# A down product in three passes, a second buffer for one tile's hidden layer, and routing steps in another order

**Profile.** One profiled execution on the slowest core, in us unless ns is written; L12 is line 12 of the kernel. 1 busy time (PEld: TensorE's weight loads), 2 busy tenths in 40 slices (PEclk: granted clock), 3 DMA queues, 4 the chain that ended last, 5 costly groups with the idle time before them and its releaser, 6 DMA issues.

```text
span 237.1 us, 5941 instructions
## 1 busy us (share of the span) xinstructions
PE 220.7 (93%) x2285; PEld 176.4 (74%) x2286; DVE 166.9 (70%) x348; ACT 121.8 (51%) x212; POOL 67.0 (28%) x77
## 2 busy tenths in 40 slices
PE   4998979899999999999999999999998999999970
PEld 1566868688887888879788689988887867566640
DVE  5499997979979889986888869967784931322130
ACT  2221758857959667347157528666666333434210
POOL 1043080240232420250011535324451344321011
PEclk9999997999999999999999999999999999999997
DMA  5999619799998770079811787997225011010000
GB/s 166 281 254 342 177 17 387 218 308 384 254 376 255 227 261 3 5 196 397 335 43 41 207 274 249 338 326 254 69 34 222 28 40 41 28 39 3 8 28 24
DMA packets 12840, 42.30 MB, mean 178 GB/s; under 512 B 2181, under 2 KB 4288, under 8 KB 12812
## 3 DMA queue, kind: packets, MB, share of 16 engines
q1 hardware_dynamic: 10812, 37.40, 48.5%
q0 software_dynamic: 1824, 4.35, 5.4%
q10 hardware_dynamic: 176, 0.17, 0.3%
HBM read 38.37 MB, written 4.98 MB: 183 GB/s over the span
## 4 chain that ended last, share of the span: by engine, by line
PE 63%; DVE 16%; DMA 9%; issue 6%; ACT 3%; POOL 0%; DVEq 0%; POOLq 0%; ACTq 0%
PE psU L1217 17%; PE psO L1029 8%; DMA out<-rows,srcid 8%; PE psS L1192 6%; PE psO L1178 5%; PE psS L1178 5%; PE psS L999 3%; PE psU L879 2%; PE psU L1083 2%; DVE hidT L1406 2%; PE psU L1009 2%; PE psM L940 2%; PE psA L983 1%; PE psO L1200 1%; PE psA L985 1%
## 5 line engine op out<-in xcount | busy, mean ns | idle before, releaser
L1217 PE MATMUL psU<-W,hidT 128*128 128x320 f16 (+1 forms) x384 | 55.1, 299 | 1.2 <-DVE hidT L1757 0.7
L1217 PEld LDWEIGHTS psU<-W,hidT 128*128 128x128 f16 x384 | 37.1, 98 | 15.7 <-DVE hidT L1757 1.0
L589 POOL DMA_INDIRECT out<-rows,srcid x11 | 17.9, 1629 | 54.2 <-ACT rows L807 53.9
L1029 PE MATMUL psO<-W,hidT 128*128 128x82 f32 x192 | 26.0, 277 | 2.4 <-DVE hidT L1406 1.3
L1029 PEld LDWEIGHTS psO<-W,hidT 128*128 128x128 f32 x192 | 23.7, 191 | 5.1 <-DVE hidT L1406 3.0
L711 ACT ACTIVATE hid<-psA 128x512 f32<-128x512 f32 x24 | 14.2, 591 | 19.4 <-PE psA L985 19.3
L1178 PE MATMUL psO<-xT,W 128*128 128x128 f16 x384 | 22.9, 219 | 0.0
L1178 PEld LDWEIGHTS psO<-xT,W 128*128 128x128 f16 x384 | 21.9, 98 | 0.4
L541 POOL TENSOR_TENSOR W<-W 128x640 f32<-128x640 f32 x5 | 6.3, 1262 | 47.2 <-DVE W L1700 34.1
L1738 DVE SCALAR_TENSOR_TENSOR W<-stage,W 128x1024 f16<-128x1024 f32 (+2 forms) x14 | 18.6, 1331 | 0.3 <-ACT W L645 0.3
L645 ACT ACTIVATE W<-stage 128x1024 f16<-128x1024 f32 (+1 forms) x14 | 16.0, 1144 | 4.3 <-DMA stage<-in_w 4.1
(11 more groups left out here) (255 smaller groups left out, 429.7 us busy)
## 6 DMA issues: line engine op xcount, KB each, us to landing
stage<-in_w SPq DMA_DIRECT2D x11, 640.0 KB, 6.1
W<-in_w SPq DMA_DIRECT2D x10, 512.0 KB, 7.0
W<-in_qk SPq DMA_DIRECT2D x12, 416.0 KB
W<-in_kvo SPq DMA_DIRECT2D x5, 968.0 KB, 7.9
stage<-in_w SPq DMA_DIRECT2D x9, 512.0 KB, 6.7
W<-in_w SPq DMA_DIRECT2D x4, 640.0 KB, 7.2
rows<-in_w SPq DMA_DIRECT2D x5, 512.0 KB
x_rows<-rows SPq DMA_DIRECT2D x12, 192.0 KB, 7.7
```

The source lines that it names most:

```text
L589: pool.indirect_dma_start(out[:, :], bass.IndirectOffsetOnAxis(ap=rows_of, axis=0), ybuf, None, bounds_check=TOK - 1, oob_is_err=False).th ...
L1029: last = mm(psO[:, j % 2, h * V:(h + wide) * V], prob[j % 2][:, h], values, start=True, stop=True)
L1217: last = mm(psU[:, 0:DM], h[:, k * P:(k + 1) * P], w, start=(k == 0 and n == 0), stop=(k == FC - 1 and n == 2))
```

**Timings so far.**

| what | before |
|---|---|
| median of 3 runs | 240.79 us (240.48 to 245.85) |
| the profiled execution's own time | 239.13 us |
| its span | 237.1 us |
| TensorE busy | 220.7 us (93%) |
| TensorE weight loads (overlap) | 176.4 us (74%) |
| VectorE busy | 166.9 us (70%) |
| ScalarE busy | 121.8 us (51%) |
| GpSimd busy | 67.0 us (28%) |
| granted TensorE clock, mean of the span | 0.986 |
| granted clock from 36 to 38 us, from 38 to 40 us | 0.50, 0.67 |
| VectorE busy from 45 to 60 us | 13.22 of 15 us |

**Reference program.**

```python
# attention: B, H, S, D = 2, 8, 768, 40, for each t
m_new = maximum(f + m, i)
C = exp(f + m - m_new) * C + exp(i - m_new) * v k^T
n = exp(f + m - m_new) * n + exp(i - m_new) * k
y = sigmoid(o) * (C q) / maximum(abs(n . q), 1)
# experts: x is (B, S, 320), E = 8, F = 1024
e = argmax(x @ w_gate) if s == 0 or sigmoid(x @ w_local) < 0.5 else e_of_token_before
p = softmax(x @ w_gate)
out = p[e] * (relu(x @ w1[e]) @ w2[e])
```

**Modification.** The down product is made in three passes over the hidden layer: all of high by high, then high by low, then low by high. It waits for the high half alone before the first pass and for the low half before the third; a new semaphore `s_yh` tells when the high half has been read, and the next tile's high half waits for that. Tile 3 has its own buffer for both halves, in the place of a later expert's W1, and its down product comes directly before tile 4's up product, without the six fillers; some late weight pieces move accordingly. The gate computation of tiles 0 to 3 is cut in two (`norms_of`, `gates_of`), and the second part comes behind tile 0's routing steps. In the attention, `weigh(0)` stands inside `make_x`, the second chunk's `own_part(2)` ahead of `factors(2, NC)`, tile 0's transposes ahead of the last logits, and some weight splits later. The filler count at the start of the experts goes from 4 to 1.

```diff
-GAP = dict(tile=4, second=6, last=5)
+GAP = dict(tile=1, last=5)
...
+        hidden2 = W1[:, LAST_E + 1].rearrange("p k f -> p (k f)")
...
+        def halves_of(t):
+
+            if isinstance(t, int) and t == LAST_E - 1:
+                return hidden2[:, 0:F], hidden2[:, F:2 * F]
+            return hh, hl
...
             def first_hidden_high(t):
 
                 act.wait_ge(s_h, t + 1)
-                wait_if(act, s_y, t)
-                nc.scalar.activation(hh, hidden_of(t)[:].rearrange("p a n -> p (a n)"), ACT.Relu).then_inc(s_hh, 1)
+                if t != LAST_E - 1:
+                    wait_if(act, s_yh, t)
+                    wait_if(act, s_hk, t)
+                nc.scalar.activation(halves_of(t)[0], hidden_of(t)[:].rearrange("p a n -> p (a n)"), ACT.Relu).then_inc(s_hh, 1)
...
             highs(20)
+            first_hidden_high(3)
             highs(21)
+            result(2)
+            tile_high(4)
             highs(22)
-            tile_high(4)
-            first_hidden_high(3)
-            result(2)
             highs(23)
...
+                own_part(2)
                 if c == 1:
                     pe.wait_ge(s_lg, 1)
                     factors(2, NC)
-                own_part(2)
...
+                if c == NC - 1:
+                    tile_transposes(0)
                 if c > 0:
                     fill(3, FILL[c][4])
                     logits(2 * (c - 1) + 1)
-                if c == NC - 1:
-                    tile_transposes(0)
...
             def down(t, e, halves=False, between={}):
-                pe.wait_ge(s_hk, t + 1)
+                hi, lo = halves_of(t)
+
+                def products(h, part, k):
+                    w = (W2[:, e, k, part] if isinstance(e, int)
+                         else W2[:, bass.ds(e, 1), k, part].rearrange("p a f -> p (a f)"))
+                    return mm(psU[:, 0:DM], h[:, k * P:(k + 1) * P], w,
+                              start=(h is hi and part == 0 and k == 0), stop=(h is lo and k == FC - 1))
+
+                pe.wait_ge(s_hh, t + 1)
                 wait_if(pe, s_yk, t)
...
+                for k in range(FC):
+                    if halves and k == FC // 2:
+                        pe.wait_ge(s_hh, t + 2)
+                    if k in between:
+                        between[k]()
+                    products(hi, 0, k)
                 if isinstance(t, int):
                     lows_done(pe, PIECES * (home(t) + 1 if t < FIXED else E))
                 for k in range(FC):
+                    last = products(hi, 1, k)
+                last.then_inc(s_yh, 1)
+                pe.wait_ge(s_hk, t + 1)
+                for k in range(FC):
                     if halves and k == FC // 2:
                         pe.wait_ge(s_hk, t + 2)
-                    if k in between:
-                        between[k]()
-                    for n, (h, part) in enumerate(((hh, 0), (hh, 1), (hl, 0))):
...
+                    last = products(lo, 0, k)
                 last.then_inc(s_y, 1)
...
-            first_up(0, {4: lambda: tile_transposes(1), 5: lambda: last_transposes(0), 7: lambda: last_transposes(1)})
+            first_up(0, {3: lambda: tile_transposes(1), 5: lambda: last_transposes(0), 6: lambda: last_transposes(1)})
...
-            down(0, 0, between={1: codes, 5: ranks})
-            first_up(2, {1: early_gates})
+            down(0, 0, between={1: codes})
+            first_up(2, {0: ranks, 2: early_gates})
...
             tile_transposes(4)
-            idle(psM[:], GAP["second"])
-            first_up(4)
-            tile_transposes(5)
             down(3, 3)
-            rest_of_slots()
+            first_up(4, {2: lambda: tile_transposes(5)})
             for t in range(LAST_E, FIXED):
...
+                if t == LAST_E:
+                    rest_of_slots()
                 tile_transposes(t + 2)
                 down(t, home(t))
...
-                    split_low(0)
                     keep_logits(0)
+                    split_low(0)
...
-                make_x(c - 1)
+                make_x(c - 1, weigh)
                 keep_logits(2 * (c - 1) - 1)
-                weigh(0)
                 weigh(1)
...
-                    split_low(piece - 1)
                     combine(1)
...
                 vv.tensor_tensor(hn, hn, rd[:, :, None].to_broadcast([P, BH, D]), ALU.mult).then_inc(s_hn, 1)
+                if between is not None:
+                    between(0)
...
             first_hidden_low(0)
             route_fill()
+            tile_low(2)
+            early_gates()
+            route_codes()
             early_slot_gates()
-            route_codes()
-            tile_low(2)
+            split_low(17)
             make_scale(NC - 1)
-            split_low(17)
             first_hidden_low(1)
```

More of the change, by code:

```diff
@@ L64 @@
 WIDE_LOGITS = 9
-GAP = dict(tile=4, second=6, last=5)
+LATE_HIGHS = {4: ((24, 25), (26,)), 5: ((27, 28), (29,)), 6: ((30, 31), ()), 7: ((32, 33, 34), ()), 8: ((35, 36, 37), ()),
+              9: ((38, 39), ()), 10: ((), ())}
+GAP = dict(tile=1, last=5)
 BIG = 2.0 ** 30
@@ L69 @@
 G_L0, G_B0, G_L1, G_A1, G_B1, G_L, G_A, G_B, G_EG = 5, 12, 16, 18, 19, 23, 25, 26, 27
-R1_KEY, R1_SUB, R1_KEPT, R1_OHB, R1_HOT, R1_SRC, R1_END = 8, 9, 12, 17, 28, 41, 44
+R1_KEY, R1_SUB, R1_KEPT, R1_OHB, R1_HOT, R1_SRC, R1_END = 8, 9, 12, 17, 28, 34, 44
 R_KEY, R_SUB, R_CODE, R_OHB, R_HOT, R_SRC, R_REST, ROUTE_STEPS = 10, 11, 14, 19, 46, 48, 67, 73
@@ L290, in build @@
         s_hh, s_xeh = sem("hidden_highs_kept"), sem("tile_highs_kept")
+        s_yh = sem("high_products_done")
         s_cb, s_tab = sem("bf16_consts_loaded"), sem("router_weights_loaded")
@@ L791, in hidden_high @@
                 act.wait_ge(s_ht, t + 1)
-                act.wait_ge(s_y, t)
+                act.wait_ge(s_yh, t)
+                act.wait_ge(s_hk, t)
                 nc.scalar.copy(hh, psO[:].rearrange("p a n -> p (a n)")).then_inc(s_hh, 1)
@@ L848, in _ @@
                 result(t - 1)
-                ahead = 24 + 3 * (t - LAST_E)
-                highs(*range(ahead, min(ahead + 2, 40)))
+                highs(*LATE_HIGHS[t][0])
                 tile_high(t + 2)
-                highs(*range(ahead + 2, min(ahead + 3, 40)))
+                highs(*LATE_HIGHS[t][1])
             first_hidden_high(FIXED - 1)
@@ L1204, in down @@
             def down(t, e, halves=False, between={}):
-                pe.wait_ge(s_hk, t + 1)
-                wait_if(pe, s_yk, t)
+                hi, lo = halves_of(t)
[5 more added lines that the diff above has]
+                pe.wait_ge(s_hh, t + 1)
+                wait_if(pe, s_yk, t)
+                if isinstance(t, int):
+                    pe.wait_ge(s_wh, PIECES * (home(t) + 1 if t < FIXED else E))
+                for k in range(FC):
[4 more added lines that the diff above has]
+                    products(hi, 0, k)
                 if isinstance(t, int):
@@ L1469, in step @@
                     scale_old(1)
+                    keep_logits(0)
                     split_low(0)
-                    keep_logits(0)
                     weigh(3)
@@ L1506, in step @@
                     early_slots()
+                    weigh(2)
                     make_scale(c - 1)
-                    weigh(2)
-                    early_gates()
+                    early_norms()
                     early_sources()
                     combine(0)
+                    scale_old(1)
                     keep_logits(2 * (c - 1))
-                    scale_old(1)
                     weigh(3)
                     split_low(piece - 2)
-                    split_low(piece - 1)
                     combine(1)
@@ L1593, in carry, with norms_of @@
                                       ALU.is_equal))
-            def gates_of(step, w, n, split):
+            def norms_of(step, w, n):
                 step(vv.tensor_reduce(w["sum"], by_token(w["exl"], n), AX.X, ALU.add))
@@ L1601, in gates_of @@
                                              op0=ALU.mult, op1=ALU.mult))
+            def gates_of(step, w, n, split):
                 step(vv.tensor_tensor(turned(w["pe"], n), by_token(w["exl"], n), turned(w["ohb"], n), ALU.mult))
@@ L1660, in early_sources, with early_norms @@
                 assert r1_steps[0] == R1_SRC
+            def early_norms():
+                dve.wait_ge(s_ra1, 1)
+                norms_of(early, r1, N1)
             def early_gates():
-                dve.wait_ge(s_ra1, 1)
                 gates_of(early, r1, N1, parts1)
@@ L1678, in tile_low, with make_x @@
                 vv.tensor_tensor(l, ps[:, 0:KC * P], h, ALU.subtract).then_inc(s_xte, 1)
-            def make_x(c):
+            def make_x(c, between=None):
                 dve.wait_ge(s_oc, NQ * (c + 1))
@@ L1756, in first_hidden_low @@
                 dve.wait_ge(s_hh, t + 1)
-                vv.scalar_tensor_tensor(out=hl, in0=hidden_of(t)[:].rearrange("p a n -> p (a n)"), scalar=0.0, in1=hh,
+                if t != LAST_E - 1:
```

(18 more changed lines are left out.)

**Predicted.** TensorE, busy for 220.7 of 237.1 us, was taken to bound the kernel. The terms 1.6 + 0.8 + 1.2 + 1.1 - 0.3 = 4.4 us gave 236.4 us, range 233.8 to 239.6.

**Outcome.** New time over old: 1.0077, so slower.

| what | before | after |
|---|---|---|
| median of 37 runs each | 240.58 us | 242.09 us |
| ratio, with its 95% interval | | 1.0077 (1.0051 to 1.0102) |
| the profiled execution's own time | 239.13 us | 240.04 us |
| its span | 237.1 us | 238.1 us |
| TensorE busy | 220.7 us | 217.8 us |

The changed kernel is slower by 0.8%, where 1.8% faster was forecast. Some executions of every kernel here have a lower mean clock and take up to 255 us; the ratios leave them out.

A forecast was written before the change was run, and what follows sets the result against it.

The forecast's parts named there:

- TensorE will wait nearly 2 us there, so I count nothing for the fillers: Expert part, before tile 3's down product: a wait of nearly 2 us for tile 2's result offsets six fillers' 1.46 us.
- The half-clock stretch: Behind the new wait for the scatter: named only in the way to end slower, with no time in the sum.
- Its own slow case: VectorE absorbs the attention gains, the scatter wait grows to 3 us and brings a half-clock stretch: 242.5 us.
- The attention, counted at 3.6 us: Attention part: 1.6 us in the second chunk, 0.8 for the decay multiply, 1.2 in the last chunk.
- The second chunk: Attention: product ahead of the factor transposes and earlier logits copy remove a 1.2 us wait, perhaps some half clock: 1.6 us.
- The last chunk: Attention's end: 0.94 us of logits moved behind tile 0's transposes, a weight split put off; experts start about 1.2 us sooner.
- The decay multiply inside the making of x: Attention: takes most of the 1.3 us of own-product waits, counted at 0.8 us.
- the earlier code and rank steps: Expert part, inside tile 0's down product: these steps come earlier in it, 0.3 us lost.
- The low halves: Expert part: starting down products on the high halves removes waits of 0.7 and 0.4 us, counted at 1.1 us.

**Why the prediction was wrong.**

**The main cause.** Tile 3's down product was put directly behind tile 2's. Both write the one bank `psU`, so the second can start only when ScalarE has taken tile 2's result out of it; that result goes into the one output buffer `ybuf`, so it needs the scatter of tile 1's result to have landed. TensorE waited 3.20 us there, and the product behind the wait took 5.02 us instead of 3.42. Put alone into the kernel before, this part made it slower by 1.46% (0.84% to 2.08%), about 3.5 us, with a wait of 2.95 us that tile 2's result ended; its trace shows some 2.4 us. With the old place given back to that product, the changed kernel measured 0.9935 (0.9898 to 0.9972) and 0.9963 (0.9913 to 1.0014) of the kernel before instead of 1.0077. So the rest of the change gains about half a per cent at best, and this part costs more than that.

**The step that failed: "TensorE will wait nearly 2 us there, so I count nothing for the fillers".** The mechanism was named rightly and sized wrongly, twice.

- *The wait.* Nearly 2 us comes out when tile 2's result goes 0.9 us earlier, for which the prediction gave no reason, and TensorE arrives no earlier: in the kernel before, the transposes ahead of that place end at 133.27 us and tile 2's result is out at 135.94, 2.7 us later, which less 0.9 is 1.8. But TensorE arrived 0.80 us earlier, and the result started only 0.37 us earlier (135.04 instead of 135.41): 2.7 + 0.8 - 0.4 = 3.1, and the wait was 3.20 us. The same prediction counted 3.6 us of gains for TensorE up to that place, so by its own terms the wait was too short. Tile 1's result did move, from 126.72 to 125.25 us; tile 2's didn't follow, because of GpSimd's order: tile 1's scatter stands behind tile 4's gather, and that one waits for the source ids that VectorE makes for all tokens. The kernel before shows the same on GpSimd:

```profile
129.16 1.04 POOL L573 DMA_INDIRECT hid<-x_rows,srcid  x1 [5.84 <-DVE srcid L1859]
130.50 1.24 POOL L589 DMA_INDIRECT out<-rows,srcid  x1 [0.31 <-issue]
```

  Tile 1's result was ready at 127.24 us there and its scatter went out at 130.50; after the change it was ready at 125.78 and went out at 129.81, 0.7 us earlier, as much as the gather ahead of it (128.47 instead of 129.16). The ready scatter stood 4.0 us on GpSimd behind that gather and the gather's wait. The Trainium skill says on the page "DMA: Bandwidth & Descriptors", section "Anatomy of one DMA — SWDGE (gpsimd) path", that DMA engines don't wait on semaphores: any wait happens on the issuing sequencer before dispatch. The trace agrees: those 4.0 us passed before the scatter was issued.
- *The clock.* The half-clock stretch was kept for the unlikely side and left out of the sum. Behind the 3.20 us of idling the granted clock was 0.50 and the product took 5.02 us instead of 3.42: 1.6 us. With the wait filled by 15 multiplies nobody needs, the product took 3.42 us at a clock of 1.00 and the profiled span was 236.1 us instead of 238.1; 0.4 of these 2.0 us stood before that place already.

Together 3.2 + 1.6 us, less the 1.46 us of fillers saved: 3.3 us lost, which is what the two timelines show between tile 4's transposes (0.80 us ahead) and its down product (2.53 us behind). The forecast had 0 there. Its own slow case, a wait of 3 us with a half-clock stretch behind it and VectorE taking back the gains of the attention, was put at 242.5 us; 242.09 came.

**The scatter wasn't the whole of the wait.** With the scatter issued ahead of the gather, the kernel measured 0.9942 (0.9897 to 0.9987) of the kernel before, and tile 2's result went out at 132.27 us, but TensorE then waited 2.63 us for the gather of tile 4. Both transfers are needed within the same 2 us, and GpSimd issues them one after the other; in the traces either order leaves one late. With tile 4's transposes put behind the product as well, so that it didn't need the gather, the kernel measured 0.9957 (0.9910 to 1.0003), no better than with the scatter alone. Before the change, the up product of tile 4 and six fillers stood in this place and covered the scatter.

**The attention, counted at 3.6 us (1.6 + 0.8 + 1.2): 1.3 us seen at the experts' start, and all of it lost again.** The experts begin 2.2 us earlier in the trace of the changed kernel, but 0.9 of that stand before the very first scores (9.50 us instead of 10.43): the 14 opening fillers took 4.49 us there and 5.91 in the kernel before. In the other traces of the changed kernel and its variants they took 4.68 to 5.94 us, and nothing that differs between these stands ahead of them, so this is read as the execution's and not the change's; both times of the wait above hold it, and their difference doesn't. With it taken off, the changed kernel's trace is 1.9 us slower than the one before, which is the 0.8% of the ratio.

The second chunk gained more than forecast: TensorE's lead grew from 0.9 us at that chunk's first scores to 2.9 at the next chunk's. Part of it is luck: the half-clock stretch (0.50 from 36 to 38 us before) isn't there, but in the run with both the scatter and tile 4's transposes moved, the same program up to that point has it again (0.50). The row of the changed kernel for these 2 us (the clock is the third number from the end):

```profile
36.00:38.00 2.00, 2.00 (x39) 1.92 (x35) 1.87 (x6) 0.67 (x2) 0.00 (x0) 1.00 1.03 434
```

The last chunk gained 1.1 us, where 1.2 was forecast. The decay multiply inside the making of x, counted at 0.8 us, did remove the 1.3 us of own-product waits, but others took their place: the lead fell from 2.9 to 1.0 us over the chunks between. TensorE now waits there 0.54 and 1.02 us for the split of the exponents' factors on GpSimd, and 0.90 us (0.27 before) for VectorE. In each of the two chunks one step of GpSimd's split takes 1.0 us longer than it did; first the two steps in the kernel before, then in the changed one:

```profile
52.02 0.66 POOL L529 TENSOR_TENSOR W<-W 32x256 bf16<-32x256 f32 x1
...
66.52 0.39 POOL L527 CAST W<-W 32x256 bf16<-32x256 f32 x1
```

```profile
49.67 1.65 POOL L539 TENSOR_TENSOR W<-W 32x256 bf16<-32x256 f32 x1
...
65.15 1.37 POOL L537 CAST W<-W 32x256 bf16<-32x256 f32 x1
```

By these numbers the two waits would be next to nothing without it. Both long steps begin 0.1 us behind the start of a weight split on VectorE (49.58 and 65.05 us) and end behind its end. So what takes the gain back here is read as GpSimd standing still during VectorE's weight splits, which now fall together with it; no run tested it.

Between the experts' start and tile 4's transposes 1.4 us more were lost, 0.9 of them in three short waits in the routing (0.26 us for a gather, 0.32 for the code step, 0.34 for tile 3's rows). The wait for the code step is what the forecast had put at 0.3 us for the earlier code and rank steps.

**The low halves, counted at 1.1 us: right.** From tile 4's down product to the last one, the changed kernel makes up 1.5 us (2.53 behind to 1.03 behind), and no down product shows a wait for its low half.

**What to carry to other kernels.**

Before two users of one buffer are put back to back, follow the whole chain that frees it, to the last queue: here output bank, result buffer, scatter, and in front of that a gather on the same queue with a wait of its own. Here a transfer's start was bounded by what stood ahead of it in its queue (4.0 us), not by when its data were ready, and a row that was harmless because another product covered it became the wait when that product moved. Size a new wait by both its ends: when the thing waited for will be there, and when the waiting engine will arrive with the gains that are counted elsewhere. Filler work that seems to be waste may cover such a wait and keep the clock (5.02 us without, 3.42 with); take it out only with the wait. And before a lead in one trace is credited to a change, see whether it is there ahead of the first thing that changed.

**What the runs showed of the hardware that was not expected.**

- The length of TensorE's idling alone didn't tell whether the half clock followed: it came behind 3.20 and 2.36 us, and not behind 2.95 and 2.63 us, though TensorE was dense before each. The Trainium skill, on the page "TensorE: Matmul & The Clock Gate", section "What's actually happening", knows two states, half and full rate; the stretches at 0.50 and 1.00 here agree.
- Issuing one indirect transfer took GpSimd about 1.0 us in most places and up to 2.4 us in others. Its place in a pair doesn't decide it: the gather of tile 4 took 1.04 us as the first of a pair, 2.36 as the second, and 1.04 as the second again in the run that also moved tile 4's transposes. In the changed kernel the gathers of 2.08 and 2.24 us (at 98.36 and 131.35 us) began 0.28 and 0.14 us behind the start of a weight split on VectorE that took 1.48 us, and ended 0.9 us behind its end, as if the issuing had begun only then. A scatter at 160.81 us, 0.04 us behind such a start, took 1.02 us all the same; no run tested this.
- From the start of its issue, the scatter of tile 1 took 5.2 us until the wait for it ended (129.81 to 135.04), with the DMA share at 0.85 and 0.91 from 132 us on; the gather of tile 5, with the old place given back to tile 3's down product, took 8.4 us (131.51 to 139.91), with the share between 0.92 and 1.04 from 134 to 140 us.
